# Mixes of the last pooled queries over all 128 rows of the array, ahead of the main mixes; scores of the last queries first

## The chip, the cores and the metric

The kernel runs on one core of a Trainium2 chip. The metric is the device time of one execution in microseconds (us), the median of several runs. All times and profile rows come from that core.

## The reference

Inputs q, k, v have the shape (4 batches, 8 heads, 576 positions, 64). Two attentions are added:

- a pooled one: q, k and v are averaged over groups of 4 positions, which leaves 144 queries and 144 keys for each head; softmax attention among them; each result row is repeated 4 times;
- a local one: each position attends to the positions less than 4 away.

The sum, laid out as 2304 tokens by 512, goes through two pairs of dense layers: `g = h - tanh(h)` with `h = x @ w_in` (512 to 2048) and `g @ w_out` back to 512, then the same with `g = h * cos(h)` and a second pair of weights. Everything is fp32.

## The kernel before

**Stages.** The attention is cut into 26 units: 20 local blocks (5 for each batch, 116 queries each) and, for each batch, two pooled units, one for each half of the heads (`hs` 0 and 1). The feed-forward stage is cut into 192 steps of two parts: `hidden(s)` multiplies a chunk of the first weight matrix (L588, 12 matmuls in fp32r, weights and data split in a high and a low part), `contract(s)` multiplies by the second matrix (L617 in the first layer pair, L636 in the second). The first 6 units (batch 0) run ahead of the feed-forward stage, in an order written out by hand. The other units are put between the parts of the steps by TensorE's own program (`attention(place)`): unit u has its scores in one place, its transposes three places later and its mixes four places later. Units and places are fixed by `start_of`. TensorE's queue holds everything in that order, and the other engines follow by semaphores.

**A pooled unit on TensorE.** 144 pooled queries do not fit in 128 columns, so the 16 last queries and 16 last keys are handled apart (`QF` = 128, `QL` = 16):

- `scores(u)`: four matmuls for four heads, 64 rows of the array by 128 columns, 144 columns of keys moving (L495). In a unit with `hs == 0` also four matmuls for the last 16 queries of all 8 heads, two heads in each: 128 rows by 32 columns, 144 moving (L498). Their result is slot 0, in which partition 32\*pair + 16\*(h%2) + s holds query s of head h.
- the softmax: VectorE finds maxima, ScalarE takes exponentials, VectorE normalises (`normalise`, L903, L904, L906) and writes the probabilities into `pr`. The probabilities of the last 16 keys stand in blocks of 128 columns of their own, 32 columns for each head of which 16 are used. The other 16 are zeros from a memset.
- `transposes(u)` (L510), copy out by ScalarE (L725).
- `mixes(u)`: for four heads, values by probabilities over the first 128 keys (128 rows by 64 columns, 128 moving, L536), then the last 16 keys added (16 rows at row 32\*h4, by 64 columns, 128 moving, L540). With `hs == 0` the last queries of all 8 heads follow: in two groups of four heads, first four matmuls over the first 128 keys (128 rows by 64 columns, 16 moving, L551), then four over the last 16 keys (16 rows, 16 moving, L555). Even heads write the result's partitions 0 to 63, odd heads 64 to 127.

An fp32 matmul of the program is two instructions on TensorE, each with its own weight load, so the profile counts two for each call: eight for four heads. A transpose and an fp32r matmul are one.

In batch 0 `mixes` is called in parts: "main" for units 4 and 5, then "last" for unit 4. In batches 1 to 3 it is called once, with "all". Only the unit with `hs == 0` has last queries, so that part runs four times in the kernel: once in batch 0, and once in each of batches 1 to 3, between two parts of the feed-forward steps.

`own_head` does not exist yet. `const_sb` holds an identity and a mask, 192 columns, loaded at the start by SyncE and copied by VectorE (L847, L848).

Of the kernel before, what the change touches and what calls it, by code (L numbers as in the profile page):

```python
# [8 lines left out]
F32 = mybir.dt.float32  # L9
# [4 lines left out]
P = 128  # L14
B, H, S, D = 4, 8, 576, 64
FACTOR = 4
# [111 lines left out]
def build(nc, qkx, vx, qkf, v4, w_in, w_out, w2_in, w2_out, const, out):  # L128
    with ExitStack() as ctx:
# [5 lines left out]
        def at(name, offset, shape, dt):  # L135
            return nc.alloc_sbuf_tensor_at(name, shape, dt, offset=origin + int(offset * KB))

        eye_r = ctx.enter_context(nc.sbuf_tensor("eye_r", [P, P], F32R))
        mask_r = ctx.enter_context(nc.sbuf_tensor("mask_r", [P, KW], F32R))
        half_pi = ctx.enter_context(nc.sbuf_tensor("half_pi", [P, 1], F32))  # L140
        stats = ctx.enter_context(nc.sbuf_tensor("stats", [P, 3, 2, 8], F32))
        negmax, guarded, recip = (stats[:, i] for i in range(3))
# [31 lines left out]
        v_other, v_third = (at(f"v_other{i}", 96 + 2.5 * i, [P, DM + P], F32) for i in range(2))  # L174
        pr_first = [at(f"pr{i}", o, [P, cols], F32) for i, o, cols in ((0, 56, 896), (1, 59.5, 640), (2, 62, 512))]
        pt_first = [at(f"pt{i}", o, [P, cols], F32) for i, o, cols in ((0, 104, 896), (1, 107.5, 640), (2, 110, 512))]
        const_sb = at("const_sb", 164, [P, P + KW], F32)
        warm = at("warm", 166, [P, 512], F32R)

        y = nc.dram_tensor("y_between", (TILES, P, KC * NT), F32, kind="Internal").ap()  # L180
# [63 lines left out]
        def slot_of(u, i):  # L244
            k, w, nb = slots_of(u)
            bank, col = (i // (k // 2), i % (k // 2) * w) if nb == 2 else (i * WIDE // 512, i * WIDE % 512)
            return ps[:, banks(u) + bank, col:col + w]
# [19 lines left out]
        def last_keys(u):  # L267

            return P * slots_of(u)[0]
# [181 lines left out]
        def _(pe):  # L451
# [8 lines left out]
            def scores(u):  # L460
                kind, b, n, hs = UNITS[u]
                bank = banks(u)

                pe.wait_ge(gathered, after(bank_user(u) + 1))
                if kind == "local":
                    i = LBUF[u]
                    pe.wait_ge(qk_ld[i], 16 * loads_upto(u))

                    by_dve = u in MASKED_BY_DVE
                    masks = mask_r[:, :].unsqueeze(1).broadcast_to([P, 4, KW])  # L470
                    for k in range(0 if by_dve else 2):
                        MM(ps[:, bank + k, 0:256].rearrange("p (a k) -> p a k", a=4), eye_r[:, :], masks, start=True, stop=False)
                    for slot in range(2 * PAIRS):
                        cols = slice(slot * KW, (slot + 1) * KW)
                        for p in range(2):
                            rows = slice(p * D, (p + 1) * D)
                            if b == 0:
                                mm = MM(ps[rows, bank + slot // 4, slot % 4 * KW:(slot % 4 + 1) * KW], qb[i][rows, cols], kb[i][rows, cols],  # L478
                                        start=by_dve, stop=(by_dve or slot % 4 == 3))
                            else:  # L480

                                pair, hf = slot // 2, slot % 2
                                window, cols = slice(hf * D, (hf + 1) * D), slice((2 * pair + p) * KW, (2 * pair + p + 1) * KW)
                                mm = MM(ps[rows, bank + hf, pair * KW:(pair + 1) * KW], qb[i][window, cols], kb[i][window, cols],  # L484
                                        start=True, stop=True)
                else:
                    if b == 0:

                        pe.wait_ge(qk_summed, after(2 * (NL - 1) + 2))
                        pe.wait_ge(qk_summed_v, after(2))  # L490
                    else:
                        pe.wait_ge(qk_accumulated, 48 * b)
                    for h4 in range(4):
                        pair, rows = 2 * hs + h4 // 2, slice(D * (h4 % 2), D * (h4 % 2) + D)
                        mm = MM(slot_of(u, head_slot(u, h4)), qd[rows, pair, 0:QF], kd[rows, pair, :], start=True, stop=True)  # L495
                    if hs == 0:
                        for pair in range(PAIRS):
                            mm = MM(slot_of(u, 0)[32 * pair:32 * (pair + 1)], ql[:, pair, :], kd[:, pair, :], start=True, stop=True)  # L498
                mm.then_inc(scored, 1)

            def transposes(u):
# [11 lines left out]
            def mixes(u, part="all"):  # L513
                kind, b, n, hs = UNITS[u]
                p_t, bank = pt_of(u), banks(u)
                pe.wait_ge(evacuated, after(u + 1))
                if kind == "local":
                    i = LBUF[u]
                    pe.wait_ge(v_ld[i], 16 * loads_upto(u))
                    for pair in range(PAIRS):  # L520
                        for hf in range(2):
                            (q0, qn, k0), keys = HALVES[n][hf], slice(hf * KW, (hf + 1) * KW)
                            for p in range(2):
                                h, q = 2 * pair + p, pair * P + p * KW + q0 - k0
                                mm = MM(ps[p * D:(p + 1) * D, bank + hf, pair * QW:pair * QW + qn],  # L525
                                        vb[i][keys, h * D:(h + 1) * D], p_t[keys, q:q + qn],
                                        start=True, stop=True)
                else:
                    if b == 0:
                        pe.wait_ge(v_added, after(2))  # L530
                    else:
                        pe.wait_ge(v_accumulated, 16 + 48 * b)

                    for h4 in range(4 if part != "last" else 0):
                        h, p, i = 4 * hs + h4, h4 % 2, head_slot(u, h4)
                        mm = MM(ps[p * D:(p + 1) * D, bank + h4 // 2, 0:QF], vd[:, h * D:(h + 1) * D],  # L536
                                p_t[:, i * P:(i + 1) * P], start=True, stop=False)
                    for h4 in range(4 if part != "last" else 0):
                        p, keys, o = h4 % 2, slice(32 * h4, 32 * h4 + QL), last_keys(u)
                        mm = MM(ps[p * D:(p + 1) * D, bank + h4 // 2, 0:QF], vd[keys, DM + hs * D:DM + (hs + 1) * D],  # L540
                                p_t[keys, o:o + P], start=False, stop=True)
                    if hs == 0 and part != "main":
                        def last(h):
                            pair, p = h // 2, h % 2
                            rows = 2 * QL * pair + QL * p
                            return (ps[p * D:(p + 1) * D, bank + pair % 2, QF + QL * (pair // 2):QF + QL * (pair // 2 + 1)],
                                    slice(rows, rows + QL))
                        for g in range(2):
                            for h in range(4 * g, 4 * g + 4):
                                dst, rows = last(h)  # L550
                                mm = MM(dst, vd[:, h * D:(h + 1) * D], p_t[:, rows], start=True, stop=False)  # L551
                            for h in range(4 * g, 4 * g + 4):
                                dst, rows = last(h)
                                keys, o = slice(32 * (h % 4), 32 * (h % 4) + QL), last_keys(u) + P
                                mm = MM(dst, vd[keys, DM + g * D:DM + (g + 1) * D], p_t[keys, o + rows.start:o + rows.stop],  # L555
                                        start=False, stop=True)
                mm.then_inc(*((mixed, 1) if part == "all" else (mixed_main, 1) if part == "main" else (mixed, 2)))

            def hidden(s, parts=range(KC)):
# [281 lines left out]
        def _(ve):  # L841
# [3 lines left out]
            nc.vector.memset(half_pi[:, :], math.pi / 2).then_inc(half_pi_set, 1)  # L845
            ve.wait_ge(const_ld, 16)
            nc.vector.tensor_copy(eye_r[:, :], const_sb[:, 0:P]).then_inc(const_ready, 1)  # L847
            nc.vector.tensor_copy(mask_r[:, :], const_sb[:, P:]).then_inc(const_ready, 1)  # L848

            def top_score(u):  # L850
                ve.wait_ge(scored, after(u + 1))
# [25 lines left out]
            def normalise(u):  # L877
# [15 lines left out]
                else:  # L893
# [5 lines left out]
                    if hs == 0:  # L899
                        heads = both_banks(u)[:, WIDE:5 * WIDE].rearrange("p (b h k) -> p b h k", b=2, k=WIDE)  # L900
                        of_heads = recip[:, u % 2, 1:5].rearrange("p (b h) -> p b h", b=2).unsqueeze(3)
                        last = slot_of(u, 0)[:, QF:SD].unsqueeze(1).unsqueeze(1).broadcast_to([P, 2, 2, QL])
                        TT(apart(o + P), last, recip[:, u % 2, 0:1].unsqueeze(2).unsqueeze(3).broadcast_to([P, 2, 2, QL]), ALU.mult)  # L903
                    TT(apart(o), heads[:, :, :, QF:SD], of_heads.broadcast_to([P, 2, 2, QL]), ALU.mult)  # L904
                    p = pr_of(u)[:, 0:k * P].rearrange("p (b h k) -> p b h k", b=nb, k=P)
                    op = TT(p, scores_of(u)[:, :, :, 0:P], r.broadcast_to([P, nb, k // nb, P]), ALU.mult)  # L906
# [364 lines left out]
```

## Time and profile before

| | |
|---|---|
| median of 3 runs | 893.26 us (892.88 to 894.39) |
| profiled execution, its own time | 891.43 us |
| its span, first to last instruction | 889.6 us |
| mean granted TensorE clock | 0.999 of full speed |
| TensorE matmul busy | 881.8 us, 99% of the span |
| VectorE busy | 524.3 us, 59% |
| ScalarE busy | 359.7 us, 40% |
| GpSimd busy | 145.2 us, 16% |

PE is TensorE's matmul, PEld its weight load, DVE is VectorE, ACT ScalarE, POOL GpSimd, SP SyncE. The shares of busy time say which engine can be the bound. The chain of waits, followed back from the last instruction, says which of them set the end. A row of the timeline gives the start, the time from the first start to the last end of a run of like instructions, and how many they are.

### The profile page before, as it was taken

The page shows a single profiled execution, that of the slowest core. Times are in us where ns is not written, and L with a number is a line of the kernel's source. Part 1 is how long each engine was busy: PE and PEld are TensorE (multiplying, and loading weights), DVE is VectorE, ACT ScalarE, POOL GpSimd, SP SyncE. Part 2 cuts the span into 40 slices and gives each one's busy share as a digit, 9 for nine tenths or more (in the row PEclk, how much of TensorE's full clock was granted, in tenths as well). Part 3 has the DMA queues.
Part 4 walks back from the last instruction along what each step waited for, and adds up shares of the span by engine and source line. Part 5 has one row for each costly group of instructions (what it writes and reads, how often), then busy time and mean ns, then how long its engine had stood idle before and what let it go on. Part 6 is the DMA issues. An engine that isn't in the chain of part 4 may idle for free.

```text
span 889.6 us, 15467 instructions
## 1 busy us (share of the span) xinstructions
PE 881.8 (99%) x6109; PEld 820.6 (92%) x6109; DVE 524.3 (59%) x1070; ACT 359.7 (40%) x987; POOL 145.2 (16%) x169
## 2 busy tenths in 40 slices
PE   8999999999999999999999999999999999999998
PEld 6899999999999999999999999999899999999997
DVE  6754544545545532232254986786786786787775
ACT  6653344334434422222222543443444434434433
POOL 6779011000100000000399600000000000000000
PEclk9999999999999999999999999999999999999999
DMA  9981167016700200110342310000000100000000
GB/s 323 328 215 42 46 186 149 13 38 179 165 13 25 85 1 1 71 36 1 131 142 96 118 28 9 36 25 12 36 19 17 36 1 1 36 1 1 36 0 36
DMA packets 25464, 60.86 MB, mean 68 GB/s; under 512 B 2224, under 2 KB 5424, under 8 KB 25392
## 3 DMA queue, kind: packets, MB, share of 16 engines
q1 hardware_dynamic: 22656, 50.70, 16.5%
q0 software_dynamic: 2736, 9.18, 5.7%
q8 instruction: 48, 0.79, 0.4%
q14 instruction: 24, 0.20, 0.1%
HBM read 50.43 MB, written 9.44 MB: 67 GB/s over the span
## 4 chain that ended last, share of the span: by engine, by line
PE 98%; DVE 1%; ACT 0%; issue 0%; POOL 0%; POOLq 0%
PE ps L588 46%; PE ps L617 23%; PE ps L636 22%; PE ps L525 1%; PE ps L484 1%; PE ps L506 1%; PE ps L458 1%; PE ps L478 1%; PE ps L510 1%; PE ps L495 1%; PE ps L536 0%; PE ps L540 0%; ACT ps L712 0%; PE ps L551 0%; DVE xl L966 0%
## 5 line engine op out<-in xcount | busy, mean ns | idle before, releaser
L588 PE MATMUL ps<-xh,wi_hi 128*128 128x384 f32 x768 | 261.2, 340 | 0.3
L588 PE MATMUL ps<-xh,wi_lo 128*128 128x384 f32 x768 | 258.0, 336 | 0.0
L588 PE MATMUL ps<-xl,wi_hi 128*128 128x384 f32 x768 | 257.3, 335 | 0.0
L588 PEld LDWEIGHTS ps<-xh,wi_hi 128*128 128x128 f32 x768 | 144.2, 188 | 7.0 <-issue 0.6
L588 PEld LDWEIGHTS ps<-xl,wi_hi 128*128 128x128 f32 x768 | 144.2, 188 | 4.0
L588 PEld LDWEIGHTS ps<-xh,wi_lo 128*128 128x128 f32 x768 | 144.1, 188 | 0.0
L756 ACT ACTIVATE gh<-rem 128x384 fp32r<-128x384 f32 x96 | 50.5, 526 | 213.5 <-PE ps L636 142.1
L978 DVE TENSOR_TENSOR ps<-ps,fn 128x384 f32<-128x384 f32 x96 | 54.2, 564 | 136.7 <-ACT fn L745 136.7
L617 PE MATMUL ps<-gh,wo_hi 128*128 128x384 f32 x384 | 131.6, 343 | 0.0
L617 PE MATMUL ps<-gl,wo_hi 128*128 128x384 f32 x384 | 128.5, 335 | 0.0
L617 PE MATMUL ps<-gh,wo_lo 128*128 128x384 f32 x384 | 128.4, 334 | 0.0
L636 PE MATMUL ps<-wo_hi,gl 128*128 128x512 f32 x288 | 113.9, 396 | 0.0
L636 PE MATMUL ps<-wo_lo,gh 128*128 128x512 f32 x288 | 113.7, 395 | 0.0
L745 ACT ACTIVATE fn<-ps 128x384 f32<-128x384 f32 x96 | 49.5, 515 | 158.6 <-PE ps L588 158.6
L636 PE MATMUL ps<-wo_hi,gh 128*128 128x512 f32 x288 | 111.9, 389 | 0.0
L993 DVE TENSOR_SCALAR fn<-ps 128x384 f32<-128x384 f32 x96 | 53.4, 556 | 65.7 <-PE ps L588 65.7
L712 ACT ACTIVATE ps<-ps,stats 128x64 f32<-128x64 f32 (+1 forms) x196 | 55.2, 350 | 64.0 <-DVE stats L862 64.0
L985 DVE TENSOR_TENSOR gl<-ps,gh 128x384 fp32r<-128x384 f32 x96 | 53.4, 557 | 43.4 <-ACT gh L756 43.3
L617 PEld LDWEIGHTS ps<-gh,wo_hi 128*128 128x128 f32 x384 | 72.1, 188 | 1.8 <-issue 0.6
L756 ACT ACTIVATE gh<-ps 128x384 fp32r<-128x384 f32 x96 | 48.3, 503 | 61.9 <-DVE ps L978 61.2
L617 PEld LDWEIGHTS ps<-gh,wo_lo 128*128 128x128 f32 x384 | 72.2, 188 | 0.0
L617 PEld LDWEIGHTS ps<-gl,wo_hi 128*128 128x128 f32 x384 | 72.1, 188 | 0.0
(118 smaller groups left out, 1061.6 us busy)
## 6 DMA issues: line engine op xcount, KB each, us to landing
qk<-qkx_in SPq DMA_DIRECT2D x20, 512.0 KB, 4.3
wi_raw<-w_in_in SPq DMA_DIRECT2D x32, 256.0 KB, 5.6
wo_raw<-w_out_in SPq DMA_DIRECT2D x8, 1024.0 KB, 6.1
qkd<-qkf_in POOLq DMA_DIRECT2D x9, 640.0 KB, 7.5
vb<-vx_in SPq DMA_DIRECT2D x20, 256.0 KB, 4.0
y_between<-stage SPq DMA_DIRECT2D x6, 768.0 KB, 4.8
x<-y_between SPq DMA_DIRECT2D x6, 768.0 KB, 5.0
out<-stage SPq DMA_DIRECT2D x18, 256.0 KB, 2.1
```

The lines of the kernel that those rows point to most:

```text
L458: MM(ps[:, bank, :], warm[:, 0:P], warm[:, :], start=True, stop=True)
L478: mm = MM(ps[rows, bank + slot // 4, slot % 4 * KW:(slot % 4 + 1) * KW], qb[i][rows, cols], kb[i][rows, cols], start=by_dve, stop=(by_dve ...
L484: mm = MM(ps[rows, bank + hf, pair * KW:(pair + 1) * KW], qb[i][window, cols], kb[i][window, cols], start=True, stop=True)
L588: mm = MM(ps[:, h_bank(s), 0:NT], w, xx[:, kc, :], start=(n == 0), stop=(n == last))
L617: mm = MM(ps[:, j, 0:NT], w[:, c % 4, cols], gg[:, :], start=(first and n == 0), stop=(last and n == 2))
L636: mm = MM(ps[:, out_bank(t, j), :], gg[:, cols], w[:, c % 4, :], start=(first and n == 0), stop=(last and n == 2))
L712: e = nc.scalar.activation(slot_of(u, c), slot_of(u, c), ACT.Exp, scale=scale, bias=negmax[:, u % 2, c:c + 1], accum_out=sums_of(u)[:, c:c ...
L745: nc.scalar.activation(fn[s % 2][:, :], ps[:, h_bank(s), 0:NT], ACT.Tanh).then_inc(f_done, 1)
L756: nc.scalar.activation(gh[s % 3][:, :], place_of_g(s), ACT.Copy).then_inc(gh_done, 1)
L978: nc.vector.tensor_tensor(place_of_g(s), h, fn[s % 2][:, :], ALU.subtract).then_inc(g_done, 1)
L985: nc.vector.tensor_tensor(gl[s % 3][:, :], place_of_g(s), gh[s % 3][:, :].bitcast(F32), ALU.subtract).then_inc(gl_done, 1)
L993: nc.vector.tensor_scalar(fn[s % 2][:, :], ps[:, h_bank(s), 0:NT], 1.0 / TWO_PI, MAGIC, ALU.mult, ALU.add).then_inc(u_done, 1)
```

## The change

Four edits.

1. `scores`: with `hs == 0` the matmuls of the last queries are issued ahead of those of the four heads, not behind them.
2. `mixes`: the matmuls of the last queries are issued ahead of the main ones (where the unit is mixed in one call), head by head: the first 128 keys, then at once the last keys. The second of the two now covers all 128 rows of the array, not the 16 rows of its head.
3. `normalise`: for that, the probabilities of the last queries and last keys are multiplied by `own_head` too, which is 1 where a partition's query belongs to the column block's head (within its group of four) and 0 elsewhere. One scalar_tensor_tensor takes the place of one tensor_tensor, on the same 128x64 elements.
4. `own_head` (128x4) comes with the constants, four columns more, and is copied by a third VectorE copy at the start.

```diff
-                    if hs == 0:
-                        for pair in range(PAIRS):
-                            mm = MM(slot_of(u, 0)[32 * pair:32 * (pair + 1)], ql[:, pair, :], kd[:, pair, :], start=True, stop=True)
+                    if hs == 0:
+
+                        for pair in range(PAIRS):
+                            MM(slot_of(u, 0)[32 * pair:32 * (pair + 1)], ql[:, pair, :], kd[:, pair, :], start=True, stop=True)
...
+                    for h in range(H if hs == 0 and part != "main" else 0):
+                        pair, p, o = h // 2, h % 2, last_keys(u) + P
+                        rows, g = 2 * QL * pair + QL * p, h // 4
+                        dst = ps[p * D:(p + 1) * D, bank + pair % 2, QF + QL * g:QF + QL * (g + 1)]
+                        MM(dst, vd[:, h * D:(h + 1) * D], p_t[:, rows:rows + QL], start=True, stop=False)
+                        mm = MM(dst, vd[:, DM + g * D:DM + (g + 1) * D], p_t[:, o + rows:o + rows + QL], start=False, stop=True)
+
                     for h4 in range(4 if part != "last" else 0):
...
-                        for g in range(2):
-                            for h in range(4 * g, 4 * g + 4):
-                                dst, rows = last(h)
-                                mm = MM(dst, vd[:, h * D:(h + 1) * D], p_t[:, rows], start=True, stop=False)
-                            for h in range(4 * g, 4 * g + 4):
-                                dst, rows = last(h)
-                                keys, o = slice(32 * (h % 4), 32 * (h % 4) + QL), last_keys(u) + P
-                                mm = MM(dst, vd[keys, DM + g * D:DM + (g + 1) * D], p_t[keys, o + rows.start:o + rows.stop],
-                                        start=False, stop=True)
...
+            nc.vector.tensor_copy(own_head[:, :], const_sb[:, P + KW:]).then_inc(const_ready, 1)
...
-                        TT(apart(o + P), last, recip[:, u % 2, 0:1].unsqueeze(2).unsqueeze(3).broadcast_to([P, 2, 2, QL]), ALU.mult)
+                        nc.vector.scalar_tensor_tensor(pr_of(u)[:, o + P:o + 2 * P].rearrange("p (h k) -> p h k", k=32)[:, :, 0:QL], last,
+                                                       recip[:, u % 2, 0:1], own_head[:, :].unsqueeze(2).broadcast_to([P, 4, QL]),
+                                                       ALU.mult, ALU.mult)
...
+    const = np.concatenate([np.eye(P)] + [np.where(np.abs(col - row) < FACTOR, 0.0, MASKED / SCALE),
+                            np.arange(P)[:, None] // QL % 4 == np.arange(4)[None, :]], 1)
```

## Rows read from the trace of the kernel before

**Rows 1.** The page: busy time, share of the span, instructions of each engine

```profile
PE 881.8 (99%) x6109; PEld 820.6 (92%) x6109; DVE 524.3 (59%) x1070; ACT 359.7 (40%) x987; POOL 145.2 (16%) x169
```

**Rows 2.** The page: shares of the chain that ended last, by engine

```profile
PE 98%; DVE 1%; ACT 0%; issue 0%; POOL 0%; POOLq 0%
```

**Rows 3.** The chain from 67 to 82 us: start, length, what

```profile
68.00 0.69 PE ps L495 x8
68.69 0.38 PE ps L498 x8
...
78.40 0.59 PE ps L536 x8
78.98 0.38 PE ps L540 x8
79.36 0.34 PE ps L551 x8
79.70 0.23 PE ps L555 x8
79.94 0.34 PE ps L551 x8
80.28 0.23 PE ps L555 x8
```

**Rows 4.** The chain from 24 to 33 us, batch 0

```profile
27.46 1.00 issue
28.46 1.12 DVE x L958
29.58 1.50 DVE xl L966 x2
31.08 0.04 issue
31.13 2.01 PE ps L588 x10
```

**Rows 5.** TensorE's timeline in three cuts from 79.28 us, the last 0.22 us long

```profile
79.29 0.24 PE L551 MATMUL ps<-pr_all,vd 128*64 128x16 f32 x2
79.29 0.29 PE L551 MATMUL ps<-pr_all,vd 128*64 128x16 f32 x4
79.29 0.41 PE L551 MATMUL ps<-pr_all,vd 128*64 128x16 f32 x8
```

**Rows 6.** TensorE's timeline: a local unit's first four mixes, and all 32

```profile
40.02 0.28 PE L525 MATMUL ps<-pr_all,vb 64*64 64x58 f32 x4
40.02 0.69 PE L525 MATMUL ps<-pr_all,vb 64*64 64x58 f32 x32
```

**Rows 7.** Weight loads of L551 and L555: duration ns min/median/max, starts

```profile
L551 PEld LDWEIGHTS ps<-pr_all,vd x48: 132/137/138, 79.3 to 262.8; 128*64 128x64 f32 x48
L555 PEld LDWEIGHTS ps<-pr_all,vd x48: 127/130/131, 79.6 to 263.1; 16*64 16x64 f32 x48
```

**Rows 8.** TensorE's timeline: last-query scores begun by 68.66 us, and all

```profile
68.62 0.33 PE L498 MATMUL ps<-qkd 128*32 128x144 f32 x4
68.62 0.45 PE L498 MATMUL ps<-qkd 128*32 128x144 f32 x8
```

**Rows 9.** TensorE's weight loads, timeline, batch 0: idle before it in brackets

```profile
31.12 0.19 PEld L588 LDWEIGHTS ps<-xh,wi_hi 128*128 128x128 f32 x1 [0.44 <-DVE xl L966]
```

**Rows 10.** VectorE, groups of instructions with their shapes: busy us, mean ns

```profile
L1006 DVE SCALAR_TENSOR_TENSOR rem<-fn,ps 128x384 f32<-128x384 f32 x96 | 53.2, 554 | 3.4
L978 DVE TENSOR_TENSOR ps<-ps,fn 128x384 f32<-128x384 f32 x96 | 54.2, 564 | 136.7 <-ACT fn L745 136.7
```

**Rows 11.** VectorE's timeline: the last-query probabilities, batch 1 and batch 0

```profile
72.50 0.23 DVE L903 TENSOR_TENSOR pr_all<-ps,stats 128x64 f32<-128x64 f32 x1
72.77 0.81 DVE L906 TENSOR_TENSOR pr_all<-ps,stats 128x640 f32<-128x640 f32 x1
...
22.60 0.81 DVE L906 TENSOR_TENSOR pr<-ps,stats 128x640 f32<-128x640 f32 x1
```

**Rows 12.** TensorE's timeline: the transposes that read those probabilities

```profile
75.36 0.38 PE L510 MATMUL ps<-eye_r,pr_all 128*128 128x128 f32 x2
...
23.69 0.49 PE L510 MATMUL ps<-eye_r,pr 128*128 128x128 f32 x3
```

**Rows 13.** VectorE's timeline at the start of the kernel

```profile
2.89 0.19 DVE L848 CAST mask_r<-const_sb 128x64 fp32r<-128x64 f32 x1
...
4.96 0.43 DVE L1033 TENSOR_TENSOR pair_sums_v<-qk 128x256 f32<-128x256 f32 x1 [1.07 <-DMA qk<-qkx_in]
```

More of the change, by code:

```diff
@@ L139, in build @@
         mask_r = ctx.enter_context(nc.sbuf_tensor("mask_r", [P, KW], F32R))
+        own_head = ctx.enter_context(nc.sbuf_tensor("own_head", [P, 4], F32))
         half_pi = ctx.enter_context(nc.sbuf_tensor("half_pi", [P, 1], F32))
@@ L176, in build @@
         pt_first = [at(f"pt{i}", o, [P, cols], F32) for i, o, cols in ((0, 104, 896), (1, 107.5, 640), (2, 110, 512))]
-        const_sb = at("const_sb", 164, [P, P + KW], F32)
+        const_sb = at("const_sb", 164, [P, P + KW + 4], F32)
         warm = at("warm", 166, [P, 512], F32R)
@@ L541, in mixes @@
                                 p_t[keys, o:o + P], start=False, stop=True)
[L542 to L547, printed above, removed]
-                        for g in range(2):
-                            for h in range(4 * g, 4 * g + 4):
-                                dst, rows = last(h)
-                                mm = MM(dst, vd[:, h * D:(h + 1) * D], p_t[:, rows], start=True, stop=False)
-                            for h in range(4 * g, 4 * g + 4):
-                                dst, rows = last(h)
-                                keys, o = slice(32 * (h % 4), 32 * (h % 4) + QL), last_keys(u) + P
-                                mm = MM(dst, vd[keys, DM + g * D:DM + (g + 1) * D], p_t[keys, o + rows.start:o + rows.stop],
-                                        start=False, stop=True)
                 mm.then_inc(*((mixed, 1) if part == "all" else (mixed_main, 1) if part == "main" else (mixed, 2)))
@@ L847, in _ @@
             nc.vector.tensor_copy(eye_r[:, :], const_sb[:, 0:P]).then_inc(const_ready, 1)
-            nc.vector.tensor_copy(mask_r[:, :], const_sb[:, P:]).then_inc(const_ready, 1)
+            nc.vector.tensor_copy(mask_r[:, :], const_sb[:, P:P + KW]).then_inc(const_ready, 1)
+            nc.vector.tensor_copy(own_head[:, :], const_sb[:, P + KW:]).then_inc(const_ready, 1)
             def top_score(u):
@@ L901, in normalise @@
                         of_heads = recip[:, u % 2, 1:5].rearrange("p (b h) -> p b h", b=2).unsqueeze(3)
-                        last = slot_of(u, 0)[:, QF:SD].unsqueeze(1).unsqueeze(1).broadcast_to([P, 2, 2, QL])
-                        TT(apart(o + P), last, recip[:, u % 2, 0:1].unsqueeze(2).unsqueeze(3).broadcast_to([P, 2, 2, QL]), ALU.mult)
+                        last = slot_of(u, 0)[:, QF:SD].unsqueeze(1).broadcast_to([P, 4, QL])
+                        nc.vector.scalar_tensor_tensor(pr_of(u)[:, o + P:o + 2 * P].rearrange("p (h k) -> p h k", k=32)[:, :, 0:QL], last,
+                                                       recip[:, u % 2, 0:1], own_head[:, :].unsqueeze(2).broadcast_to([P, 4, QL]),
+                                                       ALU.mult, ALU.mult)
                     TT(apart(o), heads[:, :, :, QF:SD], of_heads.broadcast_to([P, 2, 2, QL]), ALU.mult)
@@ L1257 @@
     row, col = np.arange(P)[:, None] % KW, np.arange(KW)[None, :]
-    const = np.concatenate([np.eye(P)] + [np.where(np.abs(col - row) < FACTOR, 0.0, MASKED / SCALE)], 1)
+    const = np.concatenate([np.eye(P)] + [np.where(np.abs(col - row) < FACTOR, 0.0, MASKED / SCALE),
+                            np.arange(P)[:, None] // QL % 4 == np.arange(4)[None, :]], 1)
     arrays = {
```

## The prediction

> **What bounds the kernel now.** I read the busy shares first: TensorE's matmuls are busy for 99% of the span, VectorE for 59%, the others for less [rows 1]. The chain that ended last confirms it, since 98% of it is TensorE [rows 2]. So time counts only where TensorE's own queue gets shorter or longer, or where it starts to wait. Then I read the chain piece by piece where the changed matmuls stand. In batch 1 the scores of the unit with `hs == 0` and its mixes are all on the chain, back to back with the feed-forward matmuls [rows 3]. Batches 2 and 3 show the same pieces with the same lengths. In batch 0 they are not: from 27.46 to 31.13 us the chain runs through VectorE's gather and its low parts of x, and not through TensorE [rows 4]. So what the last queries' mixes cost counts three times, and in batch 0 only beyond the slack there.
>
> **The mixes: what they cost now.** The last queries take 0.34 + 0.23 + 0.34 + 0.23 = 1.14 us in each of the three units [rows 3]. To split this I need the pace of one record within a column half of the array. From two records to eight (three more for each half) the L551 group grows from 0.24 to 0.41 us, 0.057 us a step [rows 5]. A local unit, eight records for each of four tiles, grows from 0.28 to 0.69 us over seven steps, 0.059 [rows 6]. I take 0.058. A group on L551 has four records for each half, 4 x 0.058 = 0.23 us, and takes 0.34: 0.11 more. A group on L555 spreads its eight records over four tiles (16 rows each), two deep, 2 x 0.058 = 0.12 us, and takes 0.23: again 0.11 more. So the extra is 0.11 us at each change between the 128-row and the 16-row shape, four for each unit, and 1.14 = 12 x 0.058 + 4 x 0.11.
>
> **The mixes: what they cost after.** The number of matmuls is the same, 16 calls and 32 records. All now have the shape of 128 rows by 64 columns. Two things follow. The four changes of shape go: now it is in, L540, L551, L555, L551, L555, out; then it is in, last queries, L536 in the same shape, L540, out. That removes 4 x 0.11 = 0.44 us. But the eight calls that ran on four tiles at once now have only two, so the 32 records are 16 deep instead of 12: 16 x 0.058 = 0.93 us in place of 0.70, which adds 0.23. More rows by themselves cost nothing: the weight load takes 137 ns with 128 rows and 130 with 16 [rows 7]. Net 0.23 - 0.44 = -0.21 us a unit, and 3 x -0.21 = -0.63 us.
>
> **The order of heads.** This holds only if the two halves stay busy together. Until now the calls of one group alternate between the halves. In the new order each head issues two calls, four records, to its own half before the next head addresses the other. What the trace shows of it: of the last queries' scores, four calls of two records each on four tiles, four records had begun after 0.04 us (0.33 us for the four), and the whole group of eight takes 0.45 us [rows 8]. If calls went strictly one by one, the second record of the first call, which needs its own weight load, would have held the others back. So a record that waits for its tile lets a record for another tile pass. How many may wait, the trace does not show, as no call there has more than one record waiting for its tile. Bounds: with room for three waiting records the pace is 0.058 us for each pair, as above (0.93). With room for one, the next head is let in when the third record of its predecessor starts, 2 x 0.058 = 0.12 us a head: 7 x 0.12 + 0.23 = 1.07 us. With none, it is 3 x 0.058 = 0.17 us a head: 7 x 0.17 + 0.23 = 1.42. Without any overlap, 32 x 0.058 = 1.86 us. I take 0.93, nearest to what [rows 8] shows.
>
> The Trainium skill, page "TensorE: Matmul & The Clock Gate", section "Part 3: Packing small matmuls — row/col tiling", speaks against this: it says that matmuls start and end in strict program order, and only weight loads are pulled ahead. By that rule the sum would be that of the third rival below, with one record after another inside a head. The quick start of four tiles in [rows 8] does not fit a strict order, if both records of a call stand together in the queue, which no row shows.
>
> **Batch 0.** Its last queries' mixes are called alone, between a wait for VectorE and warming matmuls. They lose 3 changes of shape and gain 4 steps: 3 x -0.11 + 0.23 = -0.10 us. Behind them TensorE anyway waits 0.44 us for VectorE's low part of x [rows 9]. So this gain is worth 0; and up to 0.44 us of a loss would be hidden too. VectorE's own work there (gather, low parts) is released by the main mixes, which are not moved in batch 0.
>
> **The scores.** Four calls change places with four others. Both orders have three changes of shape (in, between, out), and the two pieces are 0.69 and 0.38 us [rows 3]. VectorE waits for the last record of either order. I take 0; bounds +-0.05 us a unit, half the price of one change, as the first load after a change may be longer with 128 columns than with 32: +-0.15 us over three units.
>
> **VectorE.** The scalar_tensor_tensor: with 128x384 elements it takes 554 ns against 564 for a tensor_tensor [rows 10], so on 128x64 I expect the 0.23 us of L903 [rows 11], bounds -0.05 and +0.1 for the broadcast third operand. It is hidden: in batch 1 the normalised block is finished at 73.58 us and TensorE takes it up at 75.36 [rows 11, 12], 1.8 us of cover. Batch 0 has less, 23.41 against 23.69 us, 0.28 us. If that cover went, what followed would be late by the excess. The extra constant copy: like L848, 0.19 us at most, ahead of memsets after which VectorE waits 1.07 us for the first load of q and k [rows 13]. Hidden; without that cover it would cost its 0.19 us once. The load of constants grows by 4 columns on 192, 2%; the bound is 0 to 0.02 us.
>
> **The sum** against the profiled execution: span 889.6 - 0.63 = 889.0, its time 891.43 - 0.63 = 890.8. The median of the runs shown is 893.26, 1.8 us above that execution, so the same change gives 893.26 - 0.63 = 892.6 us.
>
> **The rivals.**
> - *Only one record may wait* (chance 0.2). Last queries 1.07 us, which adds 0.14 to each unit: 3 x (-0.21 + 0.14) = -0.2 us, 893.05. For it: each of [rows 5, 6, 8] can be explained with one waiting record. Against: nothing.
> - *The excess of 0.11 us is not the change of shape but the end of a group* (0.1): only the seams that vanish altogether give it back, some of it comes back as waiting within the long group, and the result is about 0, 893.3. Against it: the excess is the same with four steps and with two.
> - *The halves take turns* (0.2): a head's four records hold back the next head. Place: the eight heads of the last queries, on the chain three times. Price: 1.42 us against 0.93, so 3 x (-0.21 + 0.49) = +0.84 us, 894.1; without any overlap 3 x (-0.21 + 0.93) = +2.2 us and some 0.4 beyond the slack of batch 0, 895.8. It decides from the point at which a head's step is over 0.13 us, since 7 x 0.13 + 0.23 = 1.14, what the last queries take now. For it: the order of calls, and the rule above. Against it: [rows 8].
> - *The change gives more* (0.05): the main mixes' first load is hidden too behind the last queries in the same shape, and the scores gain 0.05: 3 x (-0.21 - 0.05 - 0.05) = -0.9 us, 892.3.
>
> My forecast has 0.45.
>
> **How the numbers follow.** All cases but the one without any overlap lie between 892.3 and 894.1. The runs of one kernel differ by 0.9 and 1.1 us, so the range is 891.4 to 894.9. Within 0.2%, 1.8 us, a measurement can hardly tell the change from none, and every case but the extreme one falls there. Faster by more needs three times my gain: 0.08. Slower by more is the case without overlap, or something at the start that I do not see: 0.07. Same 0.85.
>
> **What would show it.** In the profile after, each of batches 1 to 3 should have a group of 32 records of shape 128x64 with 16 moving columns, taking 0.93 us from its start to that of the main mixes; 1.07, 1.42 or 1.86 tells the rivals. From the first mix to the next feed-forward matmul it should be 1.90 us instead of 2.11. The 16x64 shape with 16 moving columns should be gone. L495 and L498 should still make 1.07 us together. The prediction is wrong if the chain shows VectorE ahead of a transpose, if the two paces differ from 0.058 us, or if TensorE waits anywhere behind the mixes.

## The result and the profile after

| | before | changed |
|---|---|---|
| median, 11 runs each, taken alternately | 892.67 us | 890.69 us |
| lowest to highest | 891.02 to 894.39 | 890.33 to 891.29 |
| profiled execution: own time, span | 891.43, 889.6 | 891.15, 889.4 |

The ratio is 0.9983, 95% interval 0.9975 to 0.9991: 1.5 us faster, with 0.8 to 2.2 us as bounds. The forecast was 892.6 us in a range from 891.4, so it lies 1.9 us too high and the range missed. Two things in the table matter: the two profiled executions differ by 0.3 us only, and the runs of before spread over 3.4 us, those of the changed kernel over 1.0.

The chain of waits of the changed kernel, where the mixes of batch 1 stand (start, length, what). It answers to [rows 3]:

```profile
68.30 0.38 PE ps L497 x8
68.69 0.69 PE ps L500 x8
...
78.70 0.23 PE ps L540 x4
78.93 0.12 PE ps L541 x4
79.05 0.13 PE ps L540 x4
79.17 0.12 PE ps L541 x4
79.29 0.12 PE ps L540 x4
79.41 0.12 PE ps L541 x4
79.53 0.12 PE ps L540 x4
79.64 0.12 PE ps L541 x4
79.76 0.48 PE ps L545 x8
80.24 0.38 PE ps L549 x8
80.61 1.42 PE ps L611 x7
```

L540 and L541 are the last queries' two calls for each head, L545 and L549 the main mixes. From the first mix to the next feed-forward matmul it is 80.61 - 78.70 = 1.91 us, where it was 2.11. The other two units show the same pieces. The two score pieces are 0.38 and 0.69 us in the new order, the same lengths as before.

Batch 0 in the changed kernel, TensorE's timeline (idle time before a row in brackets):

```profile
28.91 0.30 PE L540 MATMUL ps<-pt,vd 128*64 128x16 f32 x4 [0.28 <-DVE x L956]
...
29.97 0.73 PE L459 MATMUL ps<-warm 128*128 128x512 f32 x2
...
31.43 0.45 PE L582 MATMUL ps<-xh,wi_hi 128*128 128x384 f32 x1 [0.20 <-DVE xl L964]
```

The last queries take 1.06 us there (1.15 before), and the second group of feed-forward matmuls still waits for VectorE. That row is a good mark: from it to the end of the span it is 889.4 - 31.43 = 858.0 us here, and 889.6 - 31.13 = 858.5 in before [rows 4]. I call it the steady part. The start was 0.3 us later in this execution because its first load of q and k landed later.

VectorE's new instructions, by shape (busy us, mean ns):

```profile
L899 DVE SCALAR_TENSOR_TENSOR pr_all<-ps,stats,own_head 128x64 f32<-128x64 f32 x3 | 0.8, 283 | 0.1
L843 DVE COPY own_head<-const_sb 128x4 f32<-128x4 f32 x1 | 0.2, 163 | 0.0
```

### The profile page after: what moved, and what is told of

It reads as the page before. It is cut to its first block, busy times and chain, and to the rows that moved or that the text cites. A ratio compares the mean times of both kernels' runs of the same rounds, so it can differ in the third digit from the quotient of the medians.

```text
span 889.4 us, 15468 instructions
## 1 busy us (share of the span) xinstructions
PE 881.3 (99%) x6109; PEld 820.3 (92%) x6109; DVE 524.2 (59%) x1071; ACT 359.4 (40%) x987; POOL 144.8 (16%) x169
## 4 chain that ended last, share of the span: by engine, by line
PE 98%; DVE 1%; ACT 0%; DMA 0%; issue 0%; SPq 0%
PE ps L582 46%; PE ps L611 23%; PE ps L630 22%; PE ps L527 1%; PE ps L485 1%; PE ps L508 1%; PE ps L479 1%; PE ps L512 1%; PE ps L500 1%; DMA qk<-qkx_in 0%; PE ps L545 0%; PE ps L459 0%; PE ps L549 0%; ACT ps L706 0%; PE ps L540 0%
```

## The experiments

Theory P is the prediction's: all that the change gives lies in the mixes of batches 1 to 3. Theory S is that before has a weak place early in its run, which the change removed: S1 puts it in the constants and VectorE's start, S2 in batch 0's mixes. The runs of these kernels fall into two groups (their medians lie 1.0 to 1.5 us apart in the rounds of before), and what counts is both the place of the lower group and how many runs are in the upper. I call a run upper above 892.2 us, and above 891.6 for kernels that have the new mixes in batches 1 to 3, whose lower group is 0.6 us lower.

Each run also has a mean granted clock, except those of before in the first rounds. A stretch of 3.4 us at half clock takes 0.002 off this mean. In the traces (e7, e8, e9, e14, e15) a mean of 0.998 goes with a fall of the clock behind batch 0's mixes, and no trace with 0.999 or 1.000 has one. So the column "falls" counts the runs with 0.998 or less. An upper run without a fall has its loss elsewhere.

| kernel | median us | upper runs | falls | before in the same rounds: median, upper, falls | ratio, 95% interval |
|---|---|---|---|---|---|
| changed, first | 890.69 | 0 of 11 | 0 | 892.67, 9 of 11, no clock | 0.9983 (0.9975 to 0.9991) |
| e1 before | 891.45 | 3 of 11 | 3 | 891.67, 13 of 33, 13 | 0.9996 (0.9987 to 1.0005) |
| e2 changed | 891.01 | 0 of 11 | 0 | the same | 0.9992 (0.9983 to 1.0001) |
| e3 mixes only | 891.10 | 2 of 11 | 0 | the same | 0.9988 (0.9979 to 0.9997) |
| e4 scores only | 892.39 | 6 of 11 | 5 | the same | 0.9999 (0.9990 to 1.0008) |
| e5 constants only | 891.64 | 5 of 12 | 3 | 892.20, 11 of 23, 12 | 1.0001 (0.9991 to 1.0010) |
| e8 before, nine warming | 892.65 | 6 of 11 | 6 | the same | 1.0004 (0.9995 to 1.0013) |
| e9 batch 0 old | 891.79 | 6 of 11 | 4 | 891.98, 15 of 33, 15 | 0.9996 (0.9987 to 1.0005) |
| e10 batch 0 new | 891.60 | 1 of 11 | 0 | the same | 0.9993 (0.9984 to 1.0002) |
| e11 before, gap filled | 891.03 | 0 of 11 | 0 | the same | 0.9993 (0.9984 to 1.0002) |
| e12 changed | 890.83 | 0 of 11 | 0 | the same | 0.9985 (0.9976 to 0.9994) |
| e13 changed, gap filled | 891.07 | 1 of 11 | 0 | 891.62, 7 of 21, 9 | 0.9992 (0.9983 to 1.0001) |
| e14 changed, less warming | 892.09 | 7 of 11 | 4 | the same | 0.9999 (0.9990 to 1.0008) |

e6, e7 and e15 were run once each. Most intervals include 1: a single comparison of medians can hardly tell these kernels apart, and what follows rests on the traces and on the counts.

**e1 and e2: both kernels again.** No edit.

> The kernel before, unchanged, traced once more and timed against itself, to see how much its runs differ and where. Theory P (the saving is on TensorE's path in the three mixes, -0.6 us, and the rest of the measured -2.0 us is scatter): ratio 1.000, spread as wide as 891.0 to 894.4 us, and the trace shows where a slow run loses it. Theory S (the kernel before has a weak place that the change removed, in the start or in batch 0): the extra time of its slower runs lies before 32 us in the trace, by up to 2 us against the first trace (where the steady part begins at 31.13 us), and the remaining 858.5 us are the same within 0.2.

> The changed kernel, traced once more. Theory P: -0.6 us against before, ratio 0.9993, within the scatter. Theory S: -1.5 to -2 us, ratio 0.998, with runs closer together than those of before (within 1 us). Both: 1.91 us from the first last-query mix to the next feed-forward matmul.

The changed kernel is 0.7 us faster here, not 2.0 (the interval of the ratio just includes 1), and again has no upper run. The steady part takes 889.7 - 31.12 = 858.6 us in e1 and 888.9 - 30.82 = 858.1 in e2. So the path gives about 0.5 us in both pairs of traces, and what varies is how many runs of before are upper.

**e3 and e4: one half of the change each.**

```diff
 # e3: the changed kernel, scores in the old order
                     for h4 in range(4):
                         ...
+                    if hs == 0:
+                        for pair in range(PAIRS):
+                            mm = MM(slot_of(u, 0)[32 * pair:32 * (pair + 1)], ql[:, pair, :], kd[:, pair, :], start=True, stop=True)
```

> The change without the new order of the scores. Theory P: all of the gain is left, -0.6 us against before, and the two score pieces take 0.69 and 0.38 us in the old order. Theory S: what is removed with the new order of the scores is not the weak place if this stays at -1.5 to -2 us; if it falls to -0.6 us, the rest was the scores.

e4 is the reverse: the kernel before with that block ahead of the loop.

> Only the new order of the scores, everything else as before. Theory P: 0.0 us, within 0.15. Theory S: 0 as well if the weak place is in the start or in batch 0's mixes; a gain of 1 us or more would mean that it is in batch 0's pooled scores at 20 us.

The mixes alone give the gain (0.9988), the order of the scores gives nothing (0.9999), and the falls stay with it: 5 of 11 in e4, none in e3. The traced run of e3 was an upper one, 892.29 us, and shows one way of being so:

```profile
5.63 0.77 PE L473 MATMUL ps<-mask_r,eye_r 128*128 128x256 f32 x2 [0.41 <-DMA qk<-qkx_in]
6.32 1.97 PE L479 MATMUL ps<-qk 64*64 64x64 f32 x32
8.23 1.22 PE L459 MATMUL ps<-warm 128*128 128x512 f32 x2
9.24 0.63 PE L473 MATMUL ps<-mask_r,eye_r 128*128 128x256 f32 x2
9.80 1.87 PE L479 MATMUL ps<-qk 64*64 64x64 f32 x32
11.61 0.73 PE L459 MATMUL ps<-warm 128*128 128x512 f32 x2
```

The 32 score matmuls of a local unit take 1.9 us here and 1.15 later. That is read as the lower level of the clock (1.2 GHz) and then the higher (2.4) from the pace alone: the granted clock in the profile's rows stands at 1.00 in this stretch too. By the pace the clock rises at about 11.5 us; in the first trace of before it had risen by 8 us. TensorE had idled 0.41 us for the load, but that is not enough for a late rise: in e4 it idled 0.60 us there, and its first 32 score matmuls already took 1.15 us. This loss does not show in the mean granted clock, which is 1.000 in this run and in e5's traced run, an upper one (893.03 us) with the same late rise.

**e5: only the constants and VectorE's part**; the mixes of the kernel before stand in the place of the new ones.

> Only the constants, their third copy and the scalar_tensor_tensor of the change; scores and mixes of the last queries as before (they read their own head's rows alone). Theory P (the traced saving is the mixes'): 858.5 us from the start of the steady part to the end, as before, and times like those of before, ratio 1.000. Theory S1 (what keeps the runs of the change from the slow start is the load of the constants or VectorE's start): none or few of 11 runs above 892.2 us, where before has 13 of 33 on this chip and the scores-only kernel 7 of 11. Theory S2 (it is the mixes in batch 0): a third or more of the runs above 892.2 us.

5 of 12 are upper and 3 have a fall: neither the load of the constants nor VectorE's start explains the changed kernel's close runs. That fits S2, the mixes of batch 0.

**e6 and e7: before traced twice more**, to catch an upper run.

> The kernel before once more, for its trace. If the run is above 892.2 us, both theories of the start say that TensorE's clock rises at 10 us or later in it, as in the trace of mixes-only (11.3 us), and that the steady part begins at 32 us or later but still takes 858.5 us. If it is a faster run, the clock rises by 8.1 us.

> A second look at the kernel before, with the same expectation: a run above 892.2 us has a late rise of the clock, a faster one an early rise.

e6 was a lower run (891.58). e7 was an upper one (893.03), and the expectation for it failed: its clock had risen early, in its scores at 7 us. What it lost stands behind batch 0's mixes. TensorE's timeline of e7:

```profile
28.41 0.41 PE L551 MATMUL ps<-pt,vd 128*64 128x16 f32 x8 [0.28 <-DVE x L958]
...
29.56 0.73 PE L458 MATMUL ps<-warm 128*128 128x512 f32 x2
30.27 0.41 PE L588 MATMUL ps<-xh,wi_hi 128*128 128x384 f32 x1
30.52 0.34 PE L588 MATMUL ps<-xl,wi_hi 128*128 128x384 f32 x1
...
31.23 0.69 PE L588 MATMUL ps<-xh,wi_hi 128*128 128x384 f32 x1 [0.19 <-DVE xl L966]
31.72 0.52 PE L588 MATMUL ps<-xl,wi_hi 128*128 128x384 f32 x1
...
34.28 0.45 PE L588 MATMUL ps<-xh,wi_hi 128*128 128x384 f32 x1
```

and the sum of a stretch of e7 (stretch, length, TensorE busy, granted clock):

```profile
31.00:34.00 3.00, 2.81 (x10) 0.51 1.05 386
```

The granted clock fell to half, 1.2 GHz, at 31.1 us and rose again at 34.5. A feed-forward matmul comes every 0.32 us instead of 0.175. Nine of them from 31.23 to 34.28 us took 3.05 us, where they took 32.80 - 31.13 = 1.67 in the first trace of before: 1.4 us lost, about the distance of the two groups. Theory D from here on: batch 0's old mixes let the clock fall in part of the runs, the new ones do not.

**e8: before with nine warming matmuls at the start.**

```diff
-            FILL = {0: 7, 1: 2, 2: 6, 3: 1, 4: 0, 5: 0}
+            FILL = {0: 9, 1: 2, 2: 6, 3: 1, 4: 0, 5: 0}
```

> The kernel before with nine warming matmuls ahead of the first scores in place of seven. They end at about 6.1 us at the low clock, so TensorE no longer idles for the first load of q and k (it lands between 5.0 and 5.7 us in the traces). Theory S (the slow runs are those whose clock rises late because TensorE idled there): no run above 892.2 us, the spread falls to 1 us, the median to 891.5 or a little below that of before. Theory P (scatter that has nothing to do with it): the share of slower runs stays at a third or more, and every run is up to 0.4 us later.

6 of 11 are upper, all six with a fall, although TensorE no longer waits for the load of q and k. So theory S in its form about the start does not explain most upper runs. Its trace has the same fall as e7, at 30.6 us.

**e9 and e10: the new mixes everywhere but in batch 0, and in batch 0 alone.**

```diff
 # e9; e10 has the two conditions exchanged
-                    for h in range(H if hs == 0 and part != "main" else 0):
+                    for h in range(H if hs == 0 and part == "all" else 0):
 ...
+                    if hs == 0 and part == "last":
+                        ...  # the block of the kernel before
```

> The changed kernel, but in batch 0 alone the last queries' mixes are those of before (16-row shape for their last keys, four groups); batches 1 to 3 have the new ones. Theory D (the rest of the gain is a fall of TensorE's clock to 1.2 GHz behind batch 0's mixes, at 30.5 to 31 us, which the traces of two runs of the old mixes show, and which the new mixes of batch 0 prevent): the gain of 0.6 us on the path stays in every run, but a third or more of the runs lie 1.3 to 1.7 us above the others, as in before. Theory P (the mixes of batches 1 to 3 are all): -0.6 us, with the same spread as the changed kernel.

> The reverse: batch 0 alone has the new mixes of the last queries, batches 1 to 3 the old ones; constants, probabilities and scores are those of the change. Theory D: the faster runs are like those of before, 891.0 to 891.8 us, but almost none is slower, so the median falls by 0.3 to 1 us against before only through these. Theory P: 0.0 us, spread as in before, with a third or more above 892.2.

The falls go with batch 0's mixes: 4 of 11 runs with the old ones (and 15 of 33 in before), 0 of 11 with the new. e9 has two more upper runs and e10 one, all without a fall. The path gain goes with batches 1 to 3: e9's lowest run is 890.43 us, e10's 891.26; e10's steady part takes 889.7 - 31.20 = 858.5 us as in before. Its median is 0.4 us below that of before, without any gain on the path (the interval just includes 1). The run traced in e9 (893.85) had the late rise and the fall too.

**e11: before with the gap filled.** TensorE waits there for VectorE ahead of batch 0's last mixes.

```diff
             mixes(FIRST - 1, "main")
+            pe.wait_ge(gathered, after(4))
+            keep_warm(2, 4)
 
             pe.wait_ge(first_heads, after(1))
```

> The kernel before with two warming matmuls in the gap of some 0.5 us in which TensorE waits for VectorE ahead of batch 0's last-query mixes; nothing else is changed. Theory D: the fall of the clock comes from how little TensorE does there, so it goes or becomes rare, and the runs above 892.2 us fall from a third or half to under a tenth; the faster runs stay within 0.1 us. Theory P: no difference. A third one (the fall is set by the shape of the mixes, not by the gap): the share stays.

0 of 11 upper against 15 of 33 of before in the same rounds, which chance alone would give once in 200 times, and the same counts hold for the falls. Two matmuls that compute nothing bring 1.0 us in the median (the interval of the ratio just includes 1). Nothing of the change is in this kernel.

**e12: the changed kernel a third time**, beside these.

> The changed kernel on the chip and in the rounds of the three others, to have all four combinations side by side. Theory D: fast in every run, 0.6 us below the faster runs of before, none of 11 runs in the upper group, and no fall of the clock in the trace. Theory P: some runs in the upper group, as before has.

0 of 11 again: with the others 0 of 33 upper, and no fall, against 58 of 132 upper in before and 52 falls in the 121 of these with a recorded clock. TensorE's sum in its trace:

```profile
31.00:34.00 3.00, 2.85 (x16) 1.00 1.05 387
```

**e13 and e14: the changed kernel with more and with less warming.** e13 is e11's edit on the changed kernel; e14:

```diff
             pe.wait_ge(gathered, after(4))
-            keep_warm(2, 4)
 
             hidden(0, range(0, 2))
```

> The changed kernel with the two warming matmuls in the gap of batch 0 as well. Theory D: the changed kernel shows no fall of the clock in any trace and no run in the upper group, so nothing more is to be had from the clock; what TensorE no longer waits for ahead of its second feed-forward group is at most 0.4 us. So 890.5 to 890.9 us, at or up to 0.3 us below the changed kernel's 890.8. Theory P: the same as the changed kernel within 0.1.

> The changed kernel without the two warming matmuls behind batch 0's mixes (0.57 us of work in a stretch in which TensorE waits anyway). Theory D, that the clock falls when TensorE does too little between 27 and 31 us, whatever the shape of the mixes: falls come back, a third or more of the runs lie 1.3 to 1.7 us above the others. Its rival, that the 16-row shape of the old mixes is what lets the clock fall: none of the runs is in the upper group, and the time stays at 890.8 us.

e13 gives nothing more (one run at 892.72, without a fall). e14 brings the falls back, in 4 of 11 runs against 0 of 11 in e13 and 0 of 33 in the changed kernel, though all its last-query mixes have the 128-row shape. Three more of its seven upper runs have no fall, and no trace shows where they lose. Its trace shows TensorE idle for 0.72 us, and then:

```profile
30.30 0.41 PE L582 MATMUL ps<-xh,wi_hi 128*128 128x384 f32 x1 [0.72 <-DVE xl L963]
...
31.10 0.69 PE L582 MATMUL ps<-xh,wi_hi 128*128 128x384 f32 x1
31.59 0.52 PE L582 MATMUL ps<-xl,wi_hi 128*128 128x384 f32 x1
```

and the sum of its stretch, with the clock at half:

```profile
31.00:34.00 3.00, 3.00 (x10) 0.50 1.06 389
```

So the 16-row shape is not needed for a fall, and with the old shape a filled gap prevents it (e11). Both fit that it matters how much TensorE does between 27 and 31 us, but the busy time of the profile is not the measure: in this stretch it is 3.00 us in e14, 3.72 in e7, which fell, and 3.72 and 3.44 in the changed kernel (first trace and e12), which did not.

**e15: the order of heads.**

```diff
-                    for h in range(H if hs == 0 and part != "main" else 0):
+                    for h in ((0, 2, 4, 6, 1, 3, 5, 7) if hs == 0 and part != "main" else ()):
```

> The changed kernel with the heads of the last queries in the order 0, 2, 4, 6, 1, 3, 5, 7, so that 16 instructions for one half of the array's columns come before the first for the other. It measures how many may wait for their half while others pass. If the halves still overlap fully, the last queries take 0.95 us as now. If only three may wait, the second half starts when about four of the first are left, and they take 12 x 0.058 + 16 x 0.058 = 1.6 us. With room for one, 1.8 us.

One run, 894.77 us. TensorE's timeline in batch 1:

```profile
80.15 0.29 PE L540 MATMUL ps<-pr_all,vd 128*64 128x16 f32 x2
...
80.75 0.27 PE L541 MATMUL ps<-pr_all,vd 128*64 128x16 f32 x2
80.87 0.29 PE L540 MATMUL ps<-pr_all,vd 128*64 128x16 f32 x4
80.98 0.29 PE L541 MATMUL ps<-pr_all,vd 128*64 128x16 f32 x4
81.13 0.27 PE L540 MATMUL ps<-pr_all,vd 128*64 128x16 f32 x2
...
81.76 0.27 PE L545 MATMUL ps<-pr_all,vd 128*64 128x128 f32 x1
81.77 0.21 PE L541 MATMUL ps<-pr_all,vd 128*64 128x16 f32 x1
```

Records start two by two until 80.87 us, where four start together: head 6, the last of the first half, with head 1, the first of the other. So a record passes others that wait for their half once about three are left waiting, and not twelve. The last queries take 81.77 + 0.06 - 80.15 = 1.7 us, near the 1.6 expected for three.

This run also had a fall, in the 128-row shape and with both warming matmuls in place. TensorE's timeline of batch 0 in e15:

```profile
28.66 0.29 PE L540 MATMUL ps<-pt,vd 128*64 128x16 f32 x2 [0.28 <-DVE x L956]
...
30.42 0.72 PE L459 MATMUL ps<-warm 128*128 128x512 f32 x2
...
31.65 0.53 PE L582 MATMUL ps<-xh,wi_hi 128*128 128x384 f32 x1
```

The granted clock is 0.50 from 31.5 to 34.5 us, and the mean of the run is 0.998. Here the last queries take 30.42 - 28.66 = 1.76 us in batch 0 instead of 1.06, so from 27 to 31 us TensorE idles for 0.28 us only, no more than in the changed kernel's first trace. What differs is that the records start two by two and not four by four. One run does not give the share of such falls, but it shows that the new shape alone does not keep the clock up.

## Why the prediction was right and wrong

**Right, nearly to the digit: the mixes.** The sum had 1.90 us a unit and the trace has 1.91. The last queries take 0.95 us from their start to that of the main mixes, against 0.93. TensorE's timeline of the changed kernel, batch 1:

```profile
78.63 0.30 PE L540 MATMUL ps<-pr_all,vd 128*64 128x16 f32 x4
...
79.58 0.66 PE L545 MATMUL ps<-pr_all,vd 128*64 128x128 f32 x8
```

The steady part takes 857.8 to 858.1 us in the five traces without a fall that have the new mixes in batches 1 to 3, and 858.4 to 858.7 in the seven with the old ones: 0.57 us less in the mean, against 0.63. Groups of four records, two for each half, start 0.117 us apart, the pace of 0.058. The 0.11 us for each change of shape was not measured by itself, but the total of 1.91 fits it, and does not fit the rival that put it at the end of a group.

**Right: the order of heads.** The rival that the halves take turns did not come. Sixteen calls in which each head's four records stand together ran as fast as if they alternated. The row at 78.63 us shows how: four L540 records, those of heads 0 and 1, start ahead of head 0's own L541. The rival with room for one waiting record, 1.07 us, did not come either. In the page "TensorE: Matmul & The Clock Gate" of the Trainium skill, section "Part 3: Packing small matmuls — row/col tiling", matmuls keep strict program order. By that rule the last queries would take 1.4 us or more. They took 0.95, so with two column halves the rule does not hold here, and the measurement decides. e15 shows the limit.

**Right: scores and VectorE at zero.** The score pieces kept 0.38 and 0.69 us, and e4 is at 0.9999. The scalar_tensor_tensor took 283 ns where I expected 225, within the bounds, and nothing waited for it. The third copy took 163 ns and stayed hidden.

**Wrong: the step from the profiled execution to the median.** The text said that the median is 1.8 us above that execution, "so the same change gives 893.26 - 0.63". It took these 1.8 us for scatter that both kernels share. They were not. The traced execution was one of the lower group, 891.43 us, in which the clock stays up, while 9 of 11 runs of before in those rounds were upper. In the changed kernel none is. The profile showed neither the group nor the fall, but the three runs shown, 892.9 to 894.4 us, all stood over 1.4 us above it, and that was the sign not read. Chance had a part in the size of the miss: the median of before was 891.6 to 892.2 us in the four later sets of rounds, 1.1 to 1.6 us below the 893.26 that the forecast started from. The range had a slip as well: its ends were to lie 0.9 and 1.1 us outside 892.3 and 894.1, which makes 895.2 and not 894.9 at the top, and the three runs shown do not give the 0.9. Neither touches the lower end that was missed.

**Wrong with it: batch 0 at zero.** "So this gain is worth 0" was true for the path (the 0.10 us gained there vanish behind VectorE's low part, as forecast) and false for the clock. With the old mixes there, in a stretch in which TensorE's weight loads also stood idle (0.44 us ahead of the feed-forward matmuls [rows 9]), the clock fell behind them in four runs of ten, and each time some 1.4 us were lost (measured in e7). In numbers, as an estimate: 58 of 132 upper runs times 1.4 us is 0.6 us in the mean, in the first rounds 9 of 11 times 1.4 is 1.1 us. Added to 0.6 us on the path, that is 1.2 and 1.7 us. The measured differences of the means are 1.0 (e2), 1.4 (e12) and 1.9 us (first), so path and falls together account for the result; that 9 of the first 11 runs were upper, where 49 of the 121 others were, made the first difference the largest.

**Open.** That batch 0's mixes, the gap ahead of them and the warming behind them decide about the falls is shown (e10, e11, e14). Why the new mixes keep the clock up is not. They last 0.1 us less than the old ones and yet help, so it is not time busy by the profile's count. Whether the rows used count, or three changes of shape less, or how many records run side by side (e15), no run separates. The late rise at the start, seen in e3, e5 and e9, is a second source of upper runs, and what brings it is open too; e8's trace, with two more warming matmuls, has an early rise and tells nothing of it. No version tried beats the changed kernel.

## What to carry to other kernels

Small matmuls may run faster when they are made wider: a change between array shapes cost 0.11 us here, as much as two small fp32 records, and the zeros in the unused rows cost no time that these traces show. Before a median is carried over from a profiled execution, its own time is to be compared with the spread of the runs: if it lies at an edge, the profile shows one of two cases. A stretch in which TensorE waits off the path is not free, since what it does there can decide the clock of the stretch behind it. Two matmuls that compute nothing (e11) took 1.0 us off the median of before, with 1 just inside the interval of the ratio, where the path edit is worth 0.6. The mean granted clock of each run tells such a fall without a trace.

## What the runs showed of the hardware

- TensorE's granted clock fell to 1.2 GHz for 3.4 us in five traces (e7, e8, e9, e14, e15), each time behind small matmuls with little idle time: between batch 0's main mixes and the fall TensorE's matmuls had idled 0.28 us in e9 and e15, and 1.0 us in e14. In e7 it cost 1.4 us. The changed kernel idled 0.28 and 0.56 us there (up to 31 us, first trace and e12) and kept its clock.
- In two halves of the array's columns, a matmul instruction starts ahead of earlier ones that wait for the other half: about three can be passed, not twelve (e15).
- The first scores, which need the first load of q and k, began between 5.1 and 5.9 us in the traces of nearly the same program, and by the pace of the matmuls the clock's rise after the start came between 4.9 (e4) and about 11.5 us (e3).
